# Routed layer: raw buffers by slot width, rows gathered four slots ahead, contiguous second matrices, splitting on VectorE alone

## What was changed

Narrow slots get raw buffers of their own (`raw1n`, `raw2n`), so each width has its chain of refills, and a refill is skipped when the last slot of the same width had the same expert. The third 128-row chunk of the first matrix (64 rows, twice) is now part of the same tile as the other two, so high and low parts of half the matrix are one instruction each (128x1536). VectorE makes all low parts, GpSimd only gathers and scatters. Rows are gathered four slots ahead into four pairs of buffers. The second matrix lies in DRAM as 128 rows of 8x320, so that each partition reads one contiguous piece. The loop on the queue of loads is unrolled.

```diff
-        w1_h = [sb(f"w1_h{i}", [P, 2, F2], F32R) for i in range(2)]
-        w1_l = [sb(f"w1_l{i}", [P, 2, F2], F32R) for i in range(2)]
-        w1_th = [sb(f"w1_th{i}", [P, F2], F32R) for i in range(2)]
-        w1_tl = [sb(f"w1_tl{i}", [P, F2], F32R) for i in range(2)]
+        raw1n = sb("raw1n", [P, 3, F2])
+        raw2n = sb("raw2n", [P, NT2, DM])
+        raw1_of, raw2_of = {"P": raw1, "H": raw1n}, {"P": raw2, "H": raw2n}
+        w1_h = [sb(f"w1_h{i}", [P, 3, F2], F32R) for i in range(2)]
+        w1_l = [sb(f"w1_l{i}", [P, 3, F2], F32R) for i in range(2)]
...
-        xg = [[sb(f"xg{i}{j}", [P, DM]) for j in range(2)] for i in range(2)]
+        xg = [[sb(f"xg{i}{j}", [P, DM]) for j in range(2)] for i in range(4)]
...
+            def load_routed2(s):
...
+                sp.dma_start(raw2_of[KINDS[s]][:, :, :], w2[bass.ds(e * P, P), :].rearrange("p (t n) -> p t n", n=DM), **skip).then_inc(raw2_in[KINDS[s]], 16)
+
+            def refill(s):
+
+                if NEXT[s] is not None:
+                    sp.wait_ge(sm["w1_hi"], s * 2 + 2)
+                    sp.wait_ge(sm["w1_lo"], s * 2 + 2)
+                    load_routed(NEXT[s])
+
+            def refill2(s):
+
+                if NEXT[s] is not None:
+                    sp.wait_ge(sm["w2_hi"], s * 2 + 2)
+                    sp.wait_ge(sm["w2_lo"], s * 2 + 2)
+                    load_routed2(NEXT[s])
...
+            load_routed(0)
+            load_routed2(0)
+            refill(0)
+            load_routed(2)
+            load_routed2(2)
+            refill(1)
+            refill2(0)
+            for s in range(2, NS):
+                refill(s)
+                refill2(s - 1)
...
-            gather(0)
-            gather(1)
-            w_low_tail(0)
-            w_low_tail(1)
-            w_low_second(0)
+            for s in range(4):
+                gather(s)
             for s in range(NS):
-                if s + 2 < NS:
-                    gather(s + 2)
-                    w_low_tail(s + 2)
+                if s + 4 < NS:
+                    gather(s + 4)
                 if s >= 1:
                     scatter(s - 1)
-                if s + 1 < NS:
-                    w_low_second(s + 1)
...
+                dve.tensor_tensor(w1_l[s % 2][:, :, cols], raw1_of[KINDS[s]][:, :, cols], w1_h[s % 2][:, :, cols].bitcast(F32), ALU.subtract).then_inc(sm["w1_lo"], 1)
+
+            def w2_low(s, half):
+
+                rows = slice(NT2 // 2 * half, NT2 // 2 * half + NT2 // 2)
+                dve.wait_ge(sm["w2_hi"], s * 2 + half + 1)
+                dve.tensor_tensor(w2_l[s % 2][:, rows, :], raw2_of[KINDS[s]][:, rows, :], w2_h[s % 2][:, rows, :].bitcast(F32), ALU.subtract).then_inc(sm["w2_lo"], 1)
```

More of the change, by code:

```diff
@@ L39 @@
 HALVES = sum(WIDTH)
+ORDER = [s for s in range(NS) if KINDS[s] == "P"] + [s for s in range(NS) if KINDS[s] == "H"]
+COL = [ORDER.index(s) for s in range(NS)]
+TURN = [KINDS[:s].count(KINDS[s]) for s in range(NS)]
+NEXT = [next((i for i in range(s + 1, NS) if KINDS[i] == KINDS[s]), None) for s in range(NS)]
 AREA = N // P
@@ L233, in build @@
             "gl_done h2_ready h_ready hh_done hl_done idx_ready idxs_ready int_ready int_used l2_done "
-            "fs_out hr_done hT_ready e_listed sp_passed list_done list_step sh_ready num_done num_ready ob_free ob_ready oh_ready pair_free pair_ready "
-            "pool_passed pool_set prefill prep qk_zero r_done rank_ready raw1_in raw2_in recip_done route_step "
+            "fs_out hr_done hT_ready e_listed list_done list_step sh_ready num_done num_ready ob_free ob_ready oh_ready pair_free pair_ready "
+            "pool_passed pool_set prefill prep qk_zero r_done rank_ready recip_done route_step "
             "row_ready s_done s_ready scan_done sig_done tab_T tab_in tok_done u_done vp_half vp_ready vpp_ready "
-            "w1_hi w1_lo w1_tlo w2_hi w2_lo w2_lo_b wg_in wi_cv wi_lo wo_cv wo_lo ws_done x2_ready "
+            "w1_hi w1_lo w2_hi w2_lo wg_in wi_cv wi_lo wo_cv wo_lo ws_done x2_ready "
             "wp_hi wp_lo wp_ready x_ready xh_ready xl_ready xp_ready xs_done y_ready yh_ready yl_ready zrow "
@@ L244, in build @@
         wT_in = [sem(f"wT_in{i}") for i in range(2)]
+        raw1_in = {kind: sem(f"raw1_in{kind}") for kind in "PH"}
+        raw2_in = {kind: sem(f"raw2_in{kind}") for kind in "PH"}
         fs_in = [sem(f"fs_in{i}") for i in range(2)]
@@ L249, in build @@
         slots_st = [sem(f"slots_st{i}") for i in range(2)]
-        xg_in = [[sem(f"xg_in{i}{j}") for j in range(2)] for i in range(2)]
+        xg_in = [[sem(f"xg_in{i}{j}") for j in range(2)] for i in range(4)]
         ob_out = [[sem(f"ob_out{i}{j}") for j in range(2)] for i in range(2)]
@@ L269, in gathers, with fetched @@
             return 16 * sum(1 for i in range(s + 1) if i % 2 == s % 2 and WIDTH[i] > half)
+        def fetched(s, half):
+            return 16 * sum(1 for i in range(s + 1) if i % 4 == s % 4 and WIDTH[i] > half)
         def all_blocks(eng, body, ahead, tail):
@@ L346, in load_turned @@
                 sp.dma_start(wTt[64 * half:64 * half + TAIL, :], w_outT[2 * P:DM, cols]).then_inc(wT_in[half], 16)
[L348 to L353, removed]
@@ L355, in load_routed2, with load_routed @@
-            def load_routed2(e, new):
-                skip = {} if new is None else {"cond": new > 0}
-                sp.dma_start(raw2[:, :, :], w2[bass.ds(e * F2, F2), :].rearrange("(t p) n -> p t n", p=P), **skip).then_inc(sm["raw2_in"], 16)
+            def load_routed(s):
+                raw, done = raw1_of[KINDS[s]], raw1_in[KINDS[s]]
+                e = sp.value_load(e_int[0:1, COL[s]:COL[s] + 1], min_val=0, max_val=E - 1)
+                skip = {}
+                if TURN[s]:
+                    skip = {"cond": sp.value_load(e_new[0:1, COL[s]:COL[s] + 1], min_val=0, max_val=1) > 0}
+                sp.dma_start(raw[:, 0:2, :], w1[bass.ds(e * DM, 2 * P), :].rearrange("(c p) f -> p c f", p=P), **skip).then_inc(done, 16)
+                sp.dma_start(raw[0:TAIL, 2, :], w1[bass.ds(e * DM + 2 * P, TAIL), :], **skip).then_inc(done, 16)
+                sp.dma_start(raw[64:64 + TAIL, 2, :], w1[bass.ds(e * DM + 2 * P, TAIL), :], **skip).then_inc(done, 16)
@@ L458, in lo_dense @@
                     pool.tensor_tensor(wi_tl[:, cols], wi_tr[:, cols], wi_th[:, cols].bitcast(F32), ALU.subtract).then_inc(sm["wi_lo"], 1)
[L460 to L471, removed]
             def values(t, k):
@@ L566, in gather @@
             def gather(s):
-                if s >= 2:
-                    pool.wait_ge(sm["y_ready"], s - 1)
+                if s >= 4:
+                    pool.wait_ge(sm["y_ready"], s - 3)
                 for half in range(WIDTH[s]):
@@ L572, in gather @@
                     pool.sem_inc(sm["pool_passed"], 1)
-                    pool.indirect_dma_start(xg[s % 2][half][:, :], None, x2_dram[:, :],
-                                            bass.IndirectOffsetOnAxis(ap=idx_tok[:, q:q + 1], axis=0)).then_inc(xg_in[s % 2][half], 16)
+                    pool.indirect_dma_start(xg[s % 4][half][:, :], None, x2_dram[:, :],
+                                            bass.IndirectOffsetOnAxis(ap=idx_tok[:, q:q + 1], axis=0)).then_inc(xg_in[s % 4][half], 16)
             def scatter(s):
@@ L718, in w1_high @@
                 cols = slice(512 * half, 512 * half + 512)
-                act.wait_ge(sm["raw1_in"], s * 48 + 48)
+                act.wait_ge(raw1_in[KINDS[s]], TURN[s] * 48 + 48)
                 if s >= 2:
                     act.wait_ge(sm["h2_ready"], FILL0[s - 1])
-                act.activation(w1_h[s % 2][:, :, cols], raw1[:, 0:2, cols], ACT.Copy).then_inc(sm["w1_hi"], 1)
-                act.activation(w1_th[s % 2][:, cols], raw1[:, 2, cols], ACT.Copy).then_inc(sm["w1_hi"], 1)
+                act.activation(w1_h[s % 2][:, :, cols], raw1_of[KINDS[s]][:, :, cols], ACT.Copy).then_inc(sm["w1_hi"], 1)
             def w2_high(s, half):
                 rows = slice(NT2 // 2 * half, NT2 // 2 * half + NT2 // 2)
-                act.wait_ge(sm["raw2_in"], s * 16 + 16)
+                act.wait_ge(raw2_in[KINDS[s]], TURN[s] * 16 + 16)
                 if s >= 2:
                     act.wait_ge(sm["acc2_ready"], OUT0[s - 1])
-                act.activation(w2_h[s % 2][:, rows, :], raw2[:, rows, :], ACT.Copy).then_inc(sm["w2_hi"], 1)
+                act.activation(w2_h[s % 2][:, rows, :], raw2_of[KINDS[s]][:, rows, :], ACT.Copy).then_inc(sm["w2_hi"], 1)
             def y_high(s):
@@ L1057, in w1_low @@
                 cols = slice(512 * half, 512 * half + 512)
[L1058 to L1065, removed]
+                dve.wait_ge(sm["w1_hi"], s * 2 + half + 1)
+                dve.tensor_tensor(w1_l[s % 2][:, :, cols], raw1_of[KINDS[s]][:, :, cols], w1_h[s % 2][:, :, cols].bitcast(F32), ALU.subtract).then_inc(sm["w1_lo"], 1)
[3 more added lines that the diff above has]
```

(37 more changed lines are left out.)

## The computation

```python
def _moe2_ref(x, w_gate, w1, w2):
    expert_idx = np.argmax(x @ w_gate, axis=1)
    ...
    for e in range(E):                      # E = 8
        xe = x[expert_idx == e]
        h = np.maximum(xe @ w1[e], 0.0)     # w1[e]: 320 x 1024
        ye = h @ w2[e]                      # w2[e]: 1024 x 320
        out[mask] = gate_w[mask, None] * ye
```

## The kernel as it stood

| | us |
|---|---|
| median of three runs (877.98 to 883.18) | 878.41 |
| the profiled execution | 891.37 |
| its span | 889.5 |
| TensorE busy in the span | 792.6 |
| VectorE / ScalarE / GpSimd busy | 581.5 / 407.9 / 446.9 |
| GpSimd, low parts in the routed layer (L465 and L471, from 610 us on) | 70.0 + 64.6 |

### Profiler output for the unedited kernel

One profiled execution on the slowest core, in us unless ns is written; L12 is line 12 of the kernel. 1 busy time (PEld: TensorE's weight loads), 2 busy tenths in 40 slices (PEclk: granted clock), 3 DMA queues, 4 the chain that ended last, 5 costly groups with the idle time before them and its releaser, 6 DMA issues.

```text
span 889.5 us, 17627 instructions
## 1 busy us (share of the span) xinstructions
PE 792.6 (89%) x5858; PEld 770.5 (87%) x5858; DVE 581.5 (65%) x965; ACT 407.9 (46%) x689; POOL 446.9 (50%) x357
## 2 busy tenths in 40 slices
PE   1799999899999999999899999806998999998975
PEld 1788999899989999999899999705998999998964
DVE  5565878597778877786878783445545666655440
ACT  2024454344444444453444444415656667666451
POOL 3352534344434434443443533326878887877742
PEclk9999999899999999999999999957999999999988
DMA  6931222424342332324222300040485313366730
GB/s 189 306 121 66 67 81 80 66 67 89 66 100 48 128 51 93 65 80 65 80 65 80 80 0 16 16 139 23 137 263 160 104 39 102 111 197 195 243 130 4
DMA packets 46887, 89.20 MB, mean 100 GB/s; under 512 B 6421, under 2 KB 29273, under 8 KB 46850
## 3 DMA queue, kind: packets, MB, share of 16 engines
q1 hardware_dynamic: 42962, 79.63, 32.4%
q0 software_dynamic: 3888, 9.08, 3.2%
HBM read 103.56 MB, written 9.33 MB: 127 GB/s over the span
## 4 chain that ended last, share of the span: by engine, by line
PE 54%; DMA 14%; issue 9%; DVE 8%; POOL 8%; ACT 4%; SPq 1%; POOLq 0%; DVEq 0%; ACTq 0%
PE bank L1270 14%; PE bank L1258 14%; DMA raw<-in_w 6%; PE bank L1449 6%; PE bank L1396 5%; DMA slot_table<-pair,dsti 4%; POOL w_tl L465 4%; PE bank L1214 3%; PE bank L1205 2%; PE bank L1230 2%; PE bank L1221 2%; POOL g_t L509 1%; PE bank L1411 1%; DVE g_l L951 1%; DMA tab<-slot_table,rowi 1%
## 5 line engine op out<-in xcount | busy, mean ns | idle before, releaser
L509 POOL TENSOR_TENSOR g_t<-u_t,r_t 128x512 f32<-128x512 f32 x96 | 132.3, 1378 | 216.6 <-ACT u_t L657 202.8
L652 ACT ACTIVATE r_t<-bank,neg 128x512 f32<-128x512 f32 x96 | 65.9, 686 | 220.2 <-PE bank L1258 195.9
L1270 PE MATMUL bank<-wo_h,g_h 128*128 128x328 f32 x384 | 130.1, 339 | 10.7 <-ACT x2s L669 8.7
L1270 PE MATMUL bank<-wo_h,g_l 128*128 128x328 f32 x384 | 122.8, 320 | 0.0
L1270 PE MATMUL bank<-wo_l,g_h 128*128 128x328 f32 x384 | 122.3, 319 | 0.0
L945 DVE TENSOR_SCALAR u_t<-bank 128x512 f32<-128x512 f32 x96 | 65.7, 685 | 78.1 <-ACT r_t L652 54.0
L1059 DVE TENSOR_TENSOR w_l<-raw,w_h 128x1024 fp32r<-128x1024 f32 x38 | 64.5, 1701 | 46.7 <-ACT w_th L723 46.5
L465 POOL TENSOR_TENSOR w_tl<-raw,w_th 128x512 fp32r<-128x512 f32 x38 | 72.5, 1931 | 30.9 <-ACT w_th L723 30.8
L1270 PEld LDWEIGHTS bank<-wo_h,g_h 128*128 128x128 f32 x384 | 74.5, 194 | 15.1 <-ACT x2s L669 10.1
L657 ACT ACTIVATE u_t<-u_t,half 128x512 f32<-128x512 f32 x96 | 69.4, 723 | 38.4 <-DVE u_t L945 38.4
L1258 PE MATMUL bank<-xT_h,wi_h 128*128 (+1 forms) x384 | 78.6, 287 | 1.6 <-issue 1.6
(11 more groups left out here) (210 smaller groups left out, 2084.0 us busy)
## 6 DMA issues: line engine op xcount, KB each, us to landing
raw<-in_w SPq DMA_DIRECT2D x19, 1280.0 KB
raw<-in_w SPq DMA_DIRECT2D x19, 1024.0 KB
W<-decays SPq DMA_DIRECT2D x24, 512.0 KB, 5.2
raw<-in_w SPq DMA_DIRECT2D x38, 256.0 KB
kS<-in_ktok SPq DMA_DIRECT2D x24, 256.0 KB
qT<-in_qt SPq DMA_DIRECT2D x48, 80.0 KB
kT<-in_kt SPq DMA_DIRECT2D x48, 80.0 KB
vS<-in_v SPq DMA_DIRECT2D x24, 160.0 KB, 5.1
```

The source lines that it names most:

```text
L509: pool.tensor_tensor(g_t[p % 2][:, :], u_t[p % 2][:, :], r_t[p % 2][:, :], ALU.add).then_inc(sm["g_done"], 1)
L652: act.activation(r_t[p % 2][:, :], bank_h[p % 2][:, :], ACT.Relu, bias=neg1[:, 0:1]).then_inc(sm["r_done"], 1)
L1270: mm = pe.matmul(bank_acc[tt][:, 0:DL], l[p % 4][:, c], r[:, f, :], start=f == 0 and a == 0, stop=f == NT1 - 1 and a == 2)
```

## A guess before measuring

The prediction took the one-buffer refill loop, 14.4 us a slot, to starve TensorE at narrow slots. Of about 31 us of stalls and low clock, 18 go and 13 stay: 878.4 - 18 = 860 us, range 853 to 869.

## Measured

Run time went down by 1.6%.

The changed kernel takes 867.02 us (median of 4 runs, 866.05 to 869.09) against 878.19 us of the kernel before in the same runs (877.13 to 883.18). The medians differ by 11.2 us, 1.3%. The ratio on record is 0.9839, with a 95% interval of 0.9803 to 0.9874, so 1.6%, or about 14 us; it is not the plain ratio of the two medians, which is 0.9873 and lies just inside that interval. The gain is thus known as 11 to 17 us. The forecast was 860 us, 18 us less than before, so the direction was right and the gain somewhat smaller than forecast, by either measure.

The account below looks back on a forecast made before the run.

Parts of the forecast that it names:

- Where the loop hurt: Routed layer, raw first-matrix buffer: refills 14.4 us apart, slower than TensorE wherever a narrow slot (7.3 us) comes.
- Skips more reloads: Routed layer's loads: the change skips more reloads, since the expert is compared within a width; no size given.
- Taking GpSimd out of the splitting: Routed layer's splitting: GpSimd ended the wait for each refill; without it a wide refill needs some 12 of about 15 us.
- VectorE's load: Routed layer's splitting: 1536 columns cost about 1.9 us; a wide slot asks near 11 of 15 us, narrow near 9 of 8.5.
- small stalls at narrow slots: Routed layer: VectorE's work fits over the pattern of slots, with small stalls at narrow ones; no size given.
- The bad case: VectorE's 3.8 us of splitting before hidden subtractions costs TensorE about 1.5 us at 19 slots: 890 us; over 1% slower 0.04.
- the stalls that go: Routed layer: the refill loop's stalls, about 18 us, expected to vanish, giving 878.4 - 18 = 860 us.
- TensorE's own work: Routed layer: 12 x 14.7 + 7 x 7.3 = 227 us, with transposes about 243, an estimate.
- 31 us of stalls and low clock: Routed layer before the change: about 31 us of the 274 us from first product to last, beyond TensorE's 243.
- The 13: Low clock at the start, first fills and tail of the routed layer: some 13 us together, expected to stay.

## Looking back

### Why the time went down by 11 us, and not by 18

**The main cause is the raw buffer of the narrow slots' own.** Before, every refill of the one raw buffer waited until the slot before had been split, and a turn of that loop took 14.4 us, of which 6.5 was the transfer. A narrow slot takes TensorE about 7.3 us, so beside narrow slots TensorE starved. With one pair of buffers put back into the changed kernel, the time was 887.2 us against 883.2 of the kernel before (ratio 1.004): the whole gain was gone. A part of that loss is a cost of late register reads (below); with one pair of buffers, VectorE splitting alone and the reads early, the ratio was 0.9956, still 1.2% above the full change. With the buffers by width as the main edit (GpSimd splitting, rows gathered two slots ahead and the second matrix in rows, all as before), the ratio was 0.9863, against 0.9839 of the full change. In the changed kernel no transfer stands in the chain of waits through the middle of the layer, and TensorE is busy 19.8 to 19.9 of each 20 us at full clock from 640 to 840 us. Between the second profile of the kernel before and the profile of the changed one, the routed layer got 11.6 us shorter: 7.4 of them are time in which TensorE was idle (16.0 against 8.6 us), and 4.2 are TensorE's busy time (254.2 against 250.0 us for the same matmuls), which goes with a granted clock of 0.96 over the layer before and 0.98 after.

**Where the loop hurt was forecast rightly, but only at real loads.** In the kernel before, the loop ended the waits from 628 to 700 us and from 776 to 850, where nearly every slot changes its expert; from about 700 to 765, where only one of the first-matrix loads was real, TensorE ran at full pace already.

**"Skips more reloads" was wrong.** Both kernels load the first matrix in 11 of 19 slots, read off the issue times (0.4 us for a real load, 0.1 or less for a skipped one), and the queue moves 79.63 MB in both. The gain came from when the same loads could start.

**Taking GpSimd out of the splitting was given a role that it does not have.** It did end the wait before each refill in the kernel before. But with the narrow slots' own buffers and GpSimd splitting as before, the ratio was 0.983, the same as the full change; the slack of a refill covers nearly all of the slow splits. With one buffer, VectorE alone gave 0.9956: it ends the splits 1.2 us sooner, but the transfers beside it took 7.5 to 9.5 us where they took 6.6 to 8.0, and a turn stayed near 15 us; what lengthened the transfers is open. That GpSimd and VectorE hold each other up is plain in the kernel before. Rows of its timeline (start us, us):

```profile
635.83 1.23 DVE L1059 TENSOR_TENSOR w_l<-raw,w_h 128x1024 fp32r<-128x1024 f32 x1 [2.94 <-ACT w_th L723]
635.88 4.57 POOL L465 TENSOR_TENSOR w_tl<-raw,w_th 128x512 fp32r<-128x512 f32 x2 [0.89 <-ACT w_th L723]
...
637.30 1.99 DVE L1059 TENSOR_TENSOR w_l<-raw,w_h 128x1024 fp32r<-128x1024 f32 x1 [0.24 <-ACT w_th L723]
```

The same subtraction takes VectorE 1.23 us when it starts first and 1.99 when GpSimd is at work already. In the changed kernel, without GpSimd's splits, 1536 columns take 1755 ns and 1280 take 1488. The Trainium skill's page "SBUF — State Buffer", section "Who interferes with whom", says that a VectorE instruction with two inputs in SBUF contends with a GpSimd instruction that reads SBUF, and that the order of issue decides which of the two blocks; these rows agree, with 0.76 us of delay for the one that came second. In the time of the kernel it does not show: 0.983 with GpSimd splitting beside VectorE, 0.984 without, once refills have slack.

**VectorE's load was forecast rightly.** 1.9 us was forecast for 1536 columns, 1755 ns measured; 1.5 for 1280, 1488 measured. The "small stalls at narrow slots" exist, but they stand in the wide slots' first products: a period of three slots takes 40.0 us where the matmuls make about 39.1 (four products of 7.0 or 7.7 us, two of 3.5 or 3.7, and the transposes). Each wide first product takes 8.1 us from its first matmul to its last (696.82 to 704.89, for one) instead of 7.7, with a wait of up to 0.4 us for a hidden part that VectorE splits behind the second matrix. The bad case, 1.5 us lost at each of 19 slots, did not come. (Its 890 us is about 860 + 28.5; on top of the stalls there were before, as its words have it, it would be over 900.)

**The term that was too large is the stalls that go: 18 us forecast, about 12 in the traces.** The forecast took 274 us for the routed layer, less 243 of TensorE's own work, so 31 us of stalls and low clock, and let 13 of them stay. The 274 came from one profiled execution of 891 us, 13 us longer than the timed ones. A second profile of the same kernel, at 881.75 us, has 270.2 us for the same stretch: 27, not 31. After the change it is 258.6 us, so 15.6 stay and not 13. The 243 us are an estimate, but they fall out of the difference: the gain of the layer by the traces is 27.2 - 15.6 = 11.6 us, and the timed one is 11.2 by the medians and about 14 by the ratio. So of the 6.4 us too many, 3.8 are stalls that the slow profiled execution had added (31 against 27.2), and 2.6 are stalls that stayed (15.6 against 13). The 13 were the remainder of a sum, with no terms of their own, so that they came within 3 us of what stayed is in part luck. Of the 15.6, 10.4 are at the start: from slot 0's first product at 598.75 to its second product at 625.15 are 26.4 us, for two slots' first products that take 16 with the transposes at full pace. 6.1 of it is TensorE waiting for slot 1's rows behind the split of slot 0's second matrix on VectorE; moving that split earlier cut the wait to 3.3 us, and the ratio was 0.980, which the intervals do not tell from 0.984. The low clock is most of the rest: the granted clock averages 0.78 between 600 and 620 us, part of it at the lower level of 1.2 GHz, after TensorE had been busy only 23 of the 50 us before 600, and again after the wait of 6.1 us. Slot 0's first 32 matmuls take 5.6 us, against 3.8 later on, and slot 1's 64 take 9.95, against 7.67. The other 5.2 of the 15.6 us are about what the small waits add up to, 0.9 us in each of six periods.

**The contiguous second matrix and the gathers four ahead are worth nothing that can be measured.** Undone alone, they left 0.9818 and 0.9831. The changed kernel has 37033 DMA packets where there were 46887, but no transfer of the second matrix stands in the chain of the changed kernel. In the kernel before one does: 6.2 us at 692.69 us, behind GpSimd's split of its second half, so the buffer of the second matrix had a loop of its own.

**A cost inside the change that its own gain hides.** Its queue of loads reads the expert's number and skip flag into registers behind the waits, 1.5 us from the last low part to the issue where the kernel before needed 0.34. In the kernel with one pair of buffers, GpSimd splitting and gathers two ahead, that made the ratio 1.0111; with the reads ahead of the waits it was 0.9975. The kernel with one pair of buffers and all the rest of the change (1.004) carries this cost too; with the reads early, and with the gathers and the second matrix as before, one pair and VectorE alone took 0.9956. The buffers by width are then worth about 1.2% over the splitting alone (0.9839 against 0.9956), and they also make the late reads harmless, or nearly: early reads in the changed kernel itself were not tried.

### What to carry to other kernels

When a single buffer is refilled in a chain (free, issue, transfer, convert, free), compare the turn of that chain with the shortest stage that it feeds, not with the average; a second buffer for the short stages ends the limit where speeding up one link only moves it. In such a chain, do register reads and address work ahead of the wait. Before you size a gain from the idle time in a profile, set the profiled execution's time beside the timed median, and where it is longer take a second profile: here 4.2 of the 9.6 us between the two lay in the stretch whose stalls were being counted.

### What the runs showed of the hardware that was not expected

- Two register reads on the queue of loads cost about 1.1 us between a wait and its DMA issue (0.34 us with the reads done early, 1.5 us with them late). Over the chained refills that made 12.9 us of the routed layer by the two profiles (282.7 against 269.8 us), and 1.4% by the timed ratios (1.0111 against 0.9975). The Trainium skill's page "DMA: Bandwidth & Descriptors", section "Latency and other measured facts", gives a floor of some 600 ns for a `tensor_load`. The rows here do not show that floor: the 19 reads of the expert's number are TENSOR_LOAD instructions of 0.26 to 0.48 us, median 0.27, and only with the register operations behind each one does it take 0.59 us from one read's start to the next (797.71 to 798.30).
- A skipped DMA still passes through the queue: 0.1 us or less for the issue of the first piece of the first matrix, about 0.4 for a real one.
- One kernel's routed layer differed by 4.2 us, and its dense part by 5.4, between two profiled executions. Over the fourteen profiled kernels, in which the attention and the dense layer are the same, the routed layer's first product started anywhere between 590.5 and 605.3 us; so the length of the layer that was changed says more than the whole time of a single execution.
